# Attention: value sums on VectorE, key ranges copied by GpSimd, turned weights evacuated in one instruction, queries loaded ahead of values

### What does this kernel compute?

```python
def _attn_ref(q, k, v):                      # (2, 8, 768, 64) each, float32
    block, window = (32, 16)
    k_sum = k.reshape(B, H, nb, block, D).max(axis=3)
    v_sum = v.reshape(B, H, nb, block, D).mean(axis=3)
    scores_l = scale * np.matmul(q, k.transpose(0, 1, 3, 2))
    mask_l = np.abs(pos[:, None] - pos[None, :]) < window
    scores_s = scale * np.einsum('bhsd,bhnd->bhsn', q, k_sum) + np.log(block)
    scores_all = np.concatenate([np.where(mask_l, scores_l, -1e9), scores_s], axis=-1)
    a = softmax(scores_all)
    return np.matmul(a, np.concatenate([v, v_sum], axis=2))
...
x = _moe_ref(attn_out as (B, S, H * D), ...)   # x @ w_theta, cos, sin, token mixing, channel mixing
return _moe2_ref(x, ...)                       # gelu, layer norm, spatial gate, output product
```

### Which lines change?

VectorE makes the sums of values for all pairs, and the tree of GpSimd is gone. GpSimd copies the key ranges into `ks` in place of VectorE. The two banks with turned weights are evacuated by one instruction of ScalarE. The queries of pair 2 are loaded ahead of the transposed values of pair 2 and the windowed values of pair 1; later loads keep their order.

```diff
--- before.py
+++ after.py
@@ -147,13 +147,10 @@
         ks = [at(f"ks{s}", 118880 + 5760 * s, QTILES * COLS) for s in range(2)]
         vs = [at(f"vs{s}", o, QTILES * 2 * DV) for s, o in enumerate((78848, 131072, 112640, 137312))]
         vt = [at(f"vt{s}", 143552 + 3072 * s, S) for s in range(2)]
-        vtree = [at(f"vtree{n}", 149696 + o, c) for n, (o, c) in
-                 enumerate([(0, 384), (1536, 192), (2304, 96), (2688, 48)])]
         vsum = [at(f"vsum{s}", 152576 + 96 * s, NBLK) for s in range(2)]
         vmean = [at(f"vmean{s}", 152768 + 544 * s, 2 * DV) for s in range(2)]
         probs = [at(f"probs{s}", 153856 + 6144 * s, QTILES * COLS) for s in range(2)]
-        pt = [[at(f"pt{h}{g}", 166144 + 3072 * h + 1536 * g, GROUP * P) for g in range(2)]
-              for h in range(2)]
+        pt = [at(f"pt{h}", 166144 + 3072 * h, 2 * GROUP * P) for h in range(2)]
         mask = at("mask", 172288, 3 * COLS)
         negmax = [at(f"negmax{s}", 173824 + 64 * s, QTILES) for s in range(2)]
         den = at("den", 173952, QTILES)
@@ -206,7 +203,6 @@
         kmax_done = sem("kmax_done")
         windows_done = sem("windows_done")
         vsum_made = sem("vsum_made")
-        tree_step = sem("tree_step")
         vmean_done = sem("vmean_done")
         scores_done = sem("scores_done")
         masked_done = sem("masked_done")
@@ -432,11 +428,11 @@
             sp.wait_ge(kmax_done, 1)
             sp.wait_ge(windows_done, 1)
             load_k((2, 0, 1))
+            sp.wait_ge(scores_done, 2)
+            load_q((2, 0, 1))
             sp.wait_ge(vsum_made, 1)
             load_vt((2, 0, 1))
             load_v(1)
-            sp.wait_ge(scores_done, 2)
-            load_q((2, 0, 1))
             load_w(w_att, 0, 0, 0, W_ATT)
 
             def step(pair, more, more2):
@@ -446,10 +442,7 @@
                     sp.wait_ge(kmax_done, i + 2)
                     sp.wait_ge(windows_done, i + 2)
                     load_k((i + 3, 1 - s, None))
-                    if i == 0:
-                        sp.wait_ge(vsum_made, 2)
-                    else:
-                        sp.wait_ge(tree_step, i * 5 - 4)
+                    sp.wait_ge(vsum_made, i + 2)
                     load_vt((i + 3, 1 - s, None))
                 if more2:
                     if i >= 2:
@@ -511,20 +504,15 @@
                                               hi[:, ds(first, cols)].bitcast(F32), ALU.subtract)
                 last.then_inc(w_lo, 1)
 
-            def tree(pair):
+            def windows(pair):
 
                 i, s, m = pair
-                pool.wait_ge(vt_in[s], m * 16 + 16)
-                src, width = vt[s], BLOCK
-                for n in range(5):
-                    width //= 2
-                    dst = vtree[n] if n < 4 else vsum[s]
-                    v = src[:, 0:NBLK * width * 2].rearrange("p (n two w) -> p n two w", two=2, w=width)
-                    if n:
-                        pool.wait_ge(tree_step, (i - 2) * 5 + n)
-                    pool.tensor_tensor(dst[:, 0:NBLK * width].rearrange("p (n w) -> p n w", w=width),
-                                       v[:, :, 0, :], v[:, :, 1, :], ALU.add).then_inc(tree_step, 1)
-                    src = dst
+                pool.wait_ge(k_in[s], m * 16 + 16)
+                if i >= 2:
+                    pool.wait_ge(scores_done, i * 2 - 2)
+                pool.tensor_copy(ks[s][:, :].rearrange("p (j c) -> p j c", j=QTILES)[:, :, SUMS:COLS],
+                                bass.AP(kt[s][:, :].tensor, 0, [[KPAD, P], [QT, QTILES], [1, ROWS_V]])
+                                ).then_inc(windows_done, 1)
 
             def spread_key_max(pair):
 
@@ -549,15 +537,17 @@
                 pool.memset(vmean[s][:, :], 1.0).then_inc(const_set, 1)
             pool.memset(consts[:, 0:1], float(np.float32(np.pi / 2))).then_inc(const_set, 1)
             pool.memset(consts[:, 1:2], 1e-6).then_inc(const_set, 1)
+            windows((0, 0, 0))
             spread_key_max((0, 0, 0))
+            windows((1, 1, 0))
             spread_key_max((1, 1, 0))
             spread_vmean((0, 0, 0))
 
             def pair_step(pair, more, more2):
                 i, s, m = pair
                 if more2:
+                    windows((i + 2, s, m + 1))
                     spread_key_max((i + 2, s, m + 1))
-                    tree((i + 2, s, m + 1))
                 if more:
                     spread_vmean(after(pair))
                 lo("att", i, i, s)
@@ -667,8 +657,8 @@
                 act.wait_ge(turned_done, i * 2 + (h + 1))
                 if not (isinstance(i, int) and i == 0):
                     act.wait_ge(pv_done, i * 2 + (h - 1))
-                act.activation(pt[h][0][0:COLS, :], turned(0), ACT.Copy).then_inc(pt_done, 1)
-                act.activation(pt[h][1][0:COLS, :], turned(1), ACT.Copy).then_inc(pt_done, 1)
+                act.activation(pt[h][0:COLS, :].rearrange("p (g c) -> p g c", g=2),
+                               ps[0:COLS, 4:6, 0:GROUP * P], ACT.Copy).then_inc(pt_done, 1)
 
             def x_turned(t, s):
 
@@ -855,15 +845,6 @@
                                   kt[s][:, WINDOW - 1:WINDOW - 1 + S].rearrange("p (n w) -> p n w", w=BLOCK),
                                   AX.X, ALU.max).then_inc(kmax_found, 1)
 
-            def windows(pair):
-
-                i, s, m = pair
-                if i >= 2:
-                    dve.wait_ge(scores_done, i * 2 - 2)
-                dve.tensor_copy(ks[s][:, :].rearrange("p (j c) -> p j c", j=QTILES)[:, :, SUMS:COLS],
-                                bass.AP(kt[s][:, :].tensor, 0, [[KPAD, P], [QT, QTILES], [1, ROWS_V]])
-                                ).then_inc(windows_done, 1)
-
             def mean(pair):
 
                 i, s, m = pair
@@ -880,6 +861,8 @@
 
                 i, s, m = pair
                 dve.wait_ge(vt_in[s], m * 16 + 16)
+                if i >= 2:
+                    dve.wait_ge(scores_done, i * 2 - 2)
                 dve.tensor_reduce(vsum[s][:, :], vt[s][:, :].rearrange("p (n w) -> p n w", w=BLOCK),
                                   AX.X, ALU.add).then_inc(vsum_made, 1)
 
@@ -928,13 +911,11 @@
 
             dve.memset(x_nat[:, 0:DM], 1.0).then_inc(warm_set, 1)
             key_max((0, 0, 0))
-            windows((0, 0, 0))
             sum_values((0, 0, 0))
             dve.wait_ge(mask_in, 16)
             dve.wait_ge(scores_done, 1)
             masked((0, 0, 0), 0)
             key_max((1, 1, 0))
-            windows((1, 1, 0))
             dve.wait_ge(scores_done, 2)
             mean((0, 0, 0))
             masked((0, 0, 0), 1)
@@ -948,11 +929,11 @@
                     masked((1, 1, 0), 0)
                 if more2:
                     key_max((i + 2, s, m + 1))
-                    windows((i + 2, s, m + 1))
                 if first:
                     dve.wait_ge(scores_done, 4)
                     mean((1, 1, 0))
                     masked((1, 1, 0), 1)
+                    sum_values((2, 0, 1))
                     return
                 if more:
                     dve.wait_ge(scores_done, i * 2 + 3)
@@ -963,6 +944,8 @@
                 if not first:
                     divide(before(pair))
                     normalise(before(pair), 0)
+                if more2:
+                    sum_values((i + 2, s, m + 1))
                 if more:
                     dve.wait_ge(scores_done, i * 2 + 4)
                     if not first:
@@ -1163,10 +1146,7 @@
                                              ks[s][D * r:D * r + D, j * COLS:(j + 1) * COLS],
                                              start=True, stop=True)
                 if h == mean_half(i):
-                    if i < 2:
-                        pe.wait_ge(vsum_made, i + 1)
-                    else:
-                        pe.wait_ge(tree_step, i * 5 - 5)
+                    pe.wait_ge(vsum_made, i + 1)
                     last = pe.transpose(scores(h, 0)[0:NBLK, 3 * P:4 * P], vsum[s][:, :], ident[:, :])
                 last.then_inc(scores_done, 1)
 
@@ -1175,7 +1155,7 @@
                 i, s, _ = pair
                 pe.wait_ge(probs_done, i * 2 + (h + 1))
                 if not (isinstance(i, int) and i == 0 and h == 0):
-                    pe.wait_ge(pt_done, i * 4 + 2 * h)
+                    pe.wait_ge(pt_done, i * 2 + h)
                 for w in range(2 * GROUP):
                     j = h * 2 * GROUP + w
                     for p in range(2):
@@ -1190,7 +1170,7 @@
                 if h == 0:
                     pe.wait_ge(v_in[i % V_SLOTS], i // V_SLOTS * 16 + 16)
                     pe.wait_ge(vmean_spread, i + 1)
-                pe.wait_ge(pt_done, i * 4 + (2 * h + 2))
+                pe.wait_ge(pt_done, i * 2 + (h + 1))
                 if not (isinstance(i, int) and i == 0):
                     pe.wait_ge(x_done, i * 2 + (h - 1))
                 for t in range(HALF):
@@ -1199,7 +1179,7 @@
                             w = 2 * t + c
```

(2 more changed lines are left out.)

### Where does the old version spend its time?

One profiled execution on the slowest core, in us unless ns is written; L12 is line 12 of the kernel. 1 busy time (PEld: TensorE's weight loads), 2 busy tenths in 40 slices (PEclk: granted clock), 3 DMA queues, 4 the chain that ended last, 5 costly groups with the idle time before them and its releaser, 6 DMA issues.

```text
span 375.7 us, 6470 instructions
## 1 busy us (share of the span) xinstructions
PE 354.9 (94%) x2532; PEld 313.5 (83%) x2532; DVE 224.0 (60%) x462; ACT 165.6 (44%) x293; POOL 186.6 (50%) x136
## 2 busy tenths in 40 slices
PE   5597888999999999999999999999999999999996
PEld 2475766887799999999988888888888999998885
DVE  4879996799869999998522220210364935233222
ACT  1767998699984335460343315222265403011000
POOL 1579771899887100324529977440044775333000
PEclk9869899999999999999999999999999999999999
DMA  7999859100000000300202231440000020001222
GB/s 266 414 362 355 329 164 394 74 1 3 0 2 0 2 0 0 113 0 2 98 1 58 57 92 30 122 120 2 0 0 3 0 58 0 0 0 53 88 98 97
DMA packets 11692, 32.46 MB, mean 86 GB/s; under 512 B 1424, under 2 KB 2704, under 8 KB 11024
## 3 DMA queue, kind: packets, MB, share of 16 engines
q1 hardware_dynamic: 11664, 32.07, 24.3%
HBM read 28.92 MB, written 3.15 MB: 85 GB/s over the span
## 4 chain that ended last, share of the span: by engine, by line
PE 65%; DVE 19%; ACT 6%; issue 4%; DMA 4%; SPq 1%; POOL 0%; DVEq 0%; ACTq 0%
PE ps L1142 50%; PE ps L1286 3%; PE ps L1287 3%; PE ps L1288 3%; DMA qs<-q_t 3%; DVE probs L892 2%; DVE resid L1019 2%; DVE y L1008 2%; PE ps L1201 2%; DMA vt<-v_t 1%; DVE zr L1003 1%; PE ps L1161 1%; DVE ks L863 1%; DVE zl L1008 1%; ACT zi L718 1%
## 5 line engine op out<-in xcount | busy, mean ns | idle before, releaser
L661 ACT ACTIVATE probs<-probs,negmax 128x120 f32<-128x120 f32 x96 | 30.2, 390 | 10.0 <-DVE negmax L892 10.0
L641 POOL TENSOR_TENSOR vnl<-vraw,vnh x12 | 16.9, 1441 | 34.5 <-ACT vnh L832 34.5
L1142 PE MATMUL ps<-wsh,vnl 128*128 128x384 f32 (+1 forms) x96 | 32.1, 334 | 0.0
L1142 PE MATMUL ps<-wsh,vnh 128*128 128x384 f32 (+1 forms) x96 | 32.1, 334 | 0.0
L1142 PE MATMUL ps<-wsl,vnh 128*128 128x384 f32 (+1 forms) x96 | 32.1, 334 | 0.0
L1019 DVE TENSOR_TENSOR resid<-resid,ps 128x384 f32<-128x384 f32 (+3 forms) x28 | 25.2, 946 | 6.7 <-PE ps L1288 6.7
L648 POOL TENSOR_TENSOR gl<-gated,gh 128x1536 fp32r<-128x1536 f32 x4 | 14.0, 3504 | 22.0 <-ACT gh L836 22.0
L1286 PE MATMUL ps<-w0h,zh 128*128 128x384 f32 x72 | 24.3, 337 | 0.4 <-DVE t1l L1025 0.4
L1286 PE MATMUL ps<-w1h,x 128*128 128x384 f32 x72 | 24.1, 335 | 0.5 <-issue 0.5
L836 ACT ACTIVATE gh<-gated 128x1536 fp32r<-128x1536 f32 x4 | 6.0, 1491 | 40.0 <-DVE gated L1125 40.0
L1095 DVE BATCH_NORM_STATS2 stats<-vraw 128x6 f32<-128x512 f32 x12 | 8.3, 689 | 25.7 <-ACT vraw L823 25.7
(11 more groups left out here) (159 smaller groups left out, 1133.0 us busy)
## 6 DMA issues: line engine op xcount, KB each, us to landing
vs<-v_win SPq DMA_DIRECT2D x8, 780.0 KB, 8.5
kt<-k_t SPq DMA_DIRECT2D x8, 400.0 KB, 6.4
qs<-q_t SPq DMA_DIRECT2D x8, 384.0 KB, 6.0
vt<-v_t SPq DMA_DIRECT2D x8, 384.0 KB, 6.9
out<-resid SPq DMA_DIRECT2D x12, 256.0 KB, 2.0
t<-w_tokr SPq DMA_DIRECT2D x2, 1152.0 KB, 8.0
raw<-w_sg SPq DMA_DIRECT2D x8, 288.0 KB, 2.8
raw_in<-w_in SPq DMA_DIRECT2D x8, 256.0 KB, 2.8
```

The costliest lines, as they stand in the source:

```text
L641: pool.tensor_tensor(rows(vnl[b], j, DM), rows(vraw[b], j, DM), rows(vnh[b], j, DM).bitcast(F32), ALU.subtract).then_inc(vnl_done, 1)
L661: last = act.activation(p, p, ACT.Exp, bias=negmax[s][:, j:j + 1], scale=-1.0)
L1142: last = pe.matmul(dst, a, b, start=n == 0, stop=n == len(every) - 1)
```

### How fast was the old version?

| | before |
|---|---|
| median of 3 runs | 375.49 us (374.88 to 376.82) |
| profiled execution, own time | 377.51 us |
| its span | 375.7 us |
| busy: PE, VectorE (DVE) | 354.9 us, 224.0 us |
| busy: ScalarE (ACT), GpSimd (POOL) | 165.6 us, 186.6 us |
| mean granted clock of TensorE | 0.982 |

### What happened to the run time?

Change in run time: -0.48%.

The kernel went from 375.02 us (median of 6 runs, 374.31 to 376.82) to 373.46 us (373.05 to 373.61), a ratio of 0.9952 with a 95% interval of 0.9933 to 0.9971, or 1.8 us by the ratio. The runs also lie closer together: 0.6 us from lowest to highest, where the kernel before has 2.5 us.

What follows compares the result with a forecast made beforehand. The prediction took the attention stage to be bound by VectorE and loads, with VectorE setting the pace after pair 3's keys. From 375.5 us, 1 us for early queries and 2 us for VectorE's list gave 372.5 us, range 369.5 to 375.3.

Steps and rivals of the forecast that it cites:

- The path: Attention stage, about the first 60 us: waits mostly over VectorE and loads, VectorE setting the pace once pair 3's keys land.
- the stages behind the attention: After the attention, about the first 60 us: expected simply to start earlier and keep their length.
- the 1 us from the early queries: Attention, before pair 3's keys land at 20.8 us: VectorE work moved ahead of that moment wins about 1 us.
- Its 3 us for 1.2 MB at 330 GB/s: Load queue at pair 2: queries go ahead of about 1.2 MB of values, near 3 us, removing PE's 2.94 us wait.
- The term of 2 us for VectorE's list: Attention, after pair 3's keys land: VectorE's list, 3.2 us shorter (8.9 us of copies out, 5.7 of sums in), gives 2 us.
- part of the copies' mean: VectorE's key-range copies, 1112 ns each: part of this mean was called contention with GpSimd that goes with the copies; no size given.
- ScalarE's merge: ScalarE's 16 pairs of evacuations: 0.15 to 0.2 us saved per pair, 2.8 us in all, useful in the last 10 us.
- The way to the other side: VectorE in the attention stalls on late values, 1 us in each of six pairs: about 378 us; chance of slower 0.06.

### Why was the prediction right, and where it was not?

**The main cause.** VectorE's plain copies of key ranges and GpSimd's instructions exclude each other, and the change ended that. In each of the three traces of kernels in which VectorE copies and GpSimd adds up the values in trees, one copy that takes 0.75 us alone took 2.99, 2.64 or 2.25 us, and VectorE, which sets the pace, got nothing else done meanwhile. With the copies back on VectorE and the trees back on GpSimd, and the rest of the change kept, the kernel was back at 1.0012 of the time before (0.9985 to 1.0038). With the copies left on VectorE and each tree cut to one small addition (which leaves the sums incomplete), and nothing else changed, it was at 0.9948 (0.9926 to 0.9971), where the whole change gave 0.9952. The Trainium skill, page "SBUF — State Buffer", section "Who interferes with whom", says that a VectorE copy in a mode with two ports and a GpSimd instruction lock each other out of a shared pair of ports, and that on this chip a reduction never does. By that rule the copy waits and a reduction doesn't, and the traces agree: written as a reduction the same copy took 1.33 to 1.34 us in all eight cases, beside GpSimd at full speed, and GpSimd's spreading of maxima fell from a mean of 788 ns to 422 ns. That kernel, trees and all, took 1.0010 of the time before (0.9988 to 1.0032), although VectorE's list was 0.4 us longer per pair, over 2 us in all. How much of the 1.8 us belongs to the excluding and how much to GpSimd's shorter list is not separated further.

**TensorE's clock, beside that cause.** The fast kernels also ran at a slightly higher granted clock. In 82 executions of the kernels with copies on VectorE and trees on GpSimd its mean was 0.987 and the median time 375.61 us. In 42 executions of the kernels that kept the gain (the changed one, it with the load order or the merge undone, and the one with the tree cut) they were 0.991 and 373.87 us. Among the executions at 0.99 or more, 35 and 30, the medians are 374.99 and 373.64 us. So about 1.35 of 1.75 us stay at like clock; the rest goes along with the clock. Whether the long copies lower it is not shown, though in the trace of before PE was busy for only 1.56 of the 4 us behind the long copy (36 to 40 us), and from 40 to 44 us the granted clock was 0.61.

**The direction and the size.** The forecast was 372.5 us, between 369.5 and 375.3: 3.0 us of gain, 1 from the early queries and 2 from VectorE. Measured is 373.46 us, 1.8 us of gain by the ratio. The path was named rightly for the changed kernel: VectorE sets the pace from about 20 us on (9.86 to 9.90 of each 10 us busy from 20 to 50), and the stages behind the attention kept their length to within 0.1 us. In the trace of before it doesn't hold from 20 to 30 us, where VectorE was busy for 8.74 of 10 us and PE for 9.94 at a granted clock of 0.70.

**The step that missed: the 1 us from the early queries.** PE did start on pair 2 about 3 us earlier, but the gain behind it is hardly there: with only the load order changed the ratio was 1.0017 (0.9987 to 1.0048), and with only the load order put back it was 0.9965 (0.9942 to 0.9988). The prediction saw that the keys of pair 3 keep their place in the queue, and still booked 1 us of work moved ahead of them, a size that it took from no row. (Its 3 us for 1.2 MB at 330 GB/s are 3.6 us; at the 415 GB/s of the stretch from 8 to 20 us they would be 2.9.) Between the trace of the changed kernel and that with the load order put back, 1.16 us of lead at pair 2 are 0.31 us at pair 3 and 0.08 at pair 4, because VectorE takes the keys of pair 3 at 19.68 and 19.65 us. The kernel before took these keys at 20.80 us, which is no effect of its load order: the same order gave 20.06 with the copy as a reduction and 19.98 with the tree cut, and the early queries alone 19.86.

**The term of 2 us for VectorE's list was near, for another reason than its sum.** Its sum was 3.2 us less to do: 8.9 us of copies less 5.7 us of new sums. But the mean of 1112 ns held one copy of 2.99 us; the median is 0.75 us, and in the steady pairs, where it is issued during a GpSimd instruction and waits for its rest, a copy takes about 0.95 us. A sum takes 0.94. So the regular pair isn't shorter (5.74 us now, 5.75 us with the tree cut and the copies kept), and what is left as the gain is the long copies: each of the three traces of kernels with plain copies and trees (the kernel before, it with only the queries moved ahead, and the changed one with copies and trees put back) has one, 1.5 to 2.2 us above 0.75 us, and the measured gain is 1.8 us. Of the 4.3 us between the traces of before and after, 1.1 stood before VectorE took the keys of pair 3, 2.3 came from there to the keys of pair 7, nearly all of it the long copy, and 0.9 behind; only the middle part is explained here. The prediction called contention "part of the copies' mean"; it was nearly all of what the swap could win: 8.9 - 8 x 0.75 = 2.9 us of the 3.2 in that execution. Such a stall depends on when the copy meets a run of GpSimd instructions. That it differs from one execution to the next is argued from the spread, since each kernel was traced once: the kernel before took 373.80 to 377.75 us in 58 executions, and the 12 with the tree cut lie between 373.27 and 374.89 us. The fastest executions of before are thus within 1 us of the fastest of the changed kernel (373.05 us).

**ScalarE's merge** (one instruction for two banks of turned weights) saves 0.176 us per pair of evacuations, 2.8 us in all as estimated, and none of it shows: with two evacuations again the kernel took 373.70 us, ratio 0.9960 (0.9936 to 0.9984). The prediction called it useful in the last 10 us without giving it a term of the sum; there, from the last pair's turned sums to the transposes behind it, both kernels take 7.43 us.

**The way to the other side**, VectorE standing still for late values and about 378 us, did not come: in the trace after its sums of pairs 1 to 7 wait for no load.

### What carries over to other kernels?

When moving work between VectorE and GpSimd, compare the minimum and the median of an instruction with its mean before pricing it. Here a mean of 1112 ns over a median of 750 was a wait inside one instruction, and its cause was on the other engine. A plain VectorE copy between SBUF tiles that is issued beside a long unbroken row of GpSimd instructions cost up to four times its time in these traces. Giving the copy to GpSimd ended that. Writing it as a reduction ended the waits too (none in eight cases), but it is slower alone (1.34 against 0.75 us), and here that took the gain away again. And an earlier load was worth only the time until the next late load on the same queue.

### What did the runs show of the hardware?

A waiting VectorE copy can be passed over by several GpSimd instructions that follow each other closely. In the kernel before, the copy issued at 33.21 us waited for the rest of one and for three more; by its end at 36.20 us it went on in the gap of 0.08 us at 35.58 us, between two levels of GpSimd's tree. It isn't always so. With only the load order changed, the copy issued at 20.73 us ended at 23.37 us, 0.6 us after the instruction of GpSimd that ends at 22.76 us, and the one that GpSimd issued next took 0.94 us instead of 0.41: the copy got in between these two, with no gap there. The timeline of GpSimd in that run:

```profile
22.04 0.72 POOL L510 TENSOR_TENSOR wtl<-raw,wth 128x256 fp32r<-128x256 f32 x1
22.71 0.94 POOL L535 COPY ks<-kmax 128x288 f32<-128x288 f32 x1
```

What decides between the two is not shown.

TensorE's granted clock fell one to three times in the attention in these traces, at places that differ between them, and what that costs depends on the place. It was 0.86 from 8 to 20 us in the trace after, where PE is idle for a third of the time. With the load order put back it was 1.00 there and until 50 us, with PE 79 to 86% busy in each 10 us from 20 us on, and 0.83 from 50 to 60 us, and the eight transposes behind the last pairs, on the path, took 1.84 us, not 1.09; the timelines of PE in the kernel after and in that run:

```profile
55.10 1.09 PE L1222 MATMUL ps<-ident,x_nat 128*128 128x128 f32 x8 [1.08 <-DVE x_nat L897]
```

```profile
55.19 1.84 PE L1222 MATMUL ps<-ident,x_nat 128*128 128x128 f32 x8 [1.08 <-DVE x_nat L897]
```

There 1.00 means 2.4 GHz; 0.83 is the mean of a stretch that was partly at 1.2 GHz. The first product behind the attention started at 59.88 us instead of 58.71, although the transposes had started only 0.09 us later. Single traces of these kernels can thus differ by a microsecond through the clock alone; how much of the spread of the runs that is, is not shown.
